# Copying a head's accumulators in two halves, and spreading the chunks of maxima around the value products

### What is the reference?

```python
q_pool = q.reshape(B, H, S // 2, 2, D).mean(axis=3)
scores = (1.0 / np.sqrt(D)) * np.matmul(q_pool, k.transpose(0, 1, 3, 2))
scores = scores - np.max(scores, axis=-1, keepdims=True)
attn = np.exp(scores)
attn = attn / (np.sum(attn, axis=-1, keepdims=True) + 1e-09)
x = np.matmul(attn, v)            # transposed and reshaped to [1152, 512]
h = x @ moe_w_in                  # 512 -> 2048
x = (h * np.tanh(softplus(h))) @ moe_w_out
h = x @ moe2_w_in
x = np.where(h > 0, h, np.exp(np.minimum(h, 0)) - 1) @ moe2_w_out
```

### What does the change do?

The copy of `po` becomes two copies, one for each half of the queries, with a semaphore each; the first value product of a head waits for the first, and its second half for the second. The tables of chunks change for heads 1, 2 and all later ones; the chunks of a head stay 15 (16 in head 2).

```diff
-FIRST_CHUNKS = (<head 0>,
-  ((1, 0), (2, 0), (2, 0), (1, 0), (1, 1), (2, 1), (1, 0), (1, 0), (2, 0)),
-  ((2, 1), (2, 0), (1, 0), (1, 0), (1, 1), (1, 0), (1, 1), (1, 0), (2, 1)))
-CHUNKS = ((2, 0), (1, 0), (2, 0), (0, 0), (2, 0), (2, 0), (2, 0), (2, 0), (2, 0))
+FIRST_CHUNKS = (<head 0, the same>,
+  ((1, 0), (2, 0), (2, 0), (1, 1), (1, 0), (1, 1), (1, 1), (1, 0), (1, 1)),
+  ((1, 1), (1, 1), (1, 1), (1, 0), (1, 1), (1, 1), (1, 0), (1, 1), (1, 1)))
+CHUNKS = ((1, 1), (1, 0), (1, 1), (1, 0), (1, 1), (1, 1), (1, 1), (1, 0), (1, 1))
 SPLIT_PLACE = (2, 1, 0, 1, 2, 1, 1, 2, 1)
...
             def pv(n, kt):
                 if kt == 0:
-                    wait(pe, o_copied, n)
+                    wait(pe, o_half, n)
...
                 for half in range(2):
+                    if kt == 0 and half:
+                        wait(pe, o_copied, n)
...
-                act.activation(halves(o_rows[:, o_slot(n), :]), po[:, :, 0:HQ], ACT.Copy).then_inc(o_copied, 1)
+                for half, done in enumerate((o_half, o_copied)):
+                    act.activation(o_rows[:, o_slot(n), half * HQ:half * HQ + HQ], po[:, half, 0:HQ],
+                                   ACT.Copy).then_inc(done, 1)
```

More of the change, by code:

```diff
@@ L24 @@
 EARLY_SPLIT = 2
-FIRST_CHUNKS = (((2, 0), (3, 2), (0, 1), (0, 1), (1, 0), (1, 1), (0, 0), (2, 0), (2, 1)), ((1, 0), (2, 0), (2, 0), (1, 0), (1, 1), (2, 1), (1, 0), (1, 0), (2, 0)), ((2, 1), (2, 0), (1, 0), (1, 0), (1, 1), (1, 0), (1, 1), (1, 0), (2, 1)))
-CHUNKS = ((2, 0), (1, 0), (2, 0), (0, 0), (2, 0), (2, 0), (2, 0), (2, 0), (2, 0))
+FIRST_CHUNKS = (((2, 0), (3, 2), (0, 1), (0, 1), (1, 0), (1, 1), (0, 0), (2, 0), (2, 1)), ((1, 0), (2, 0), (2, 0), (1, 1), (1, 0), (1, 1), (1, 1), (1, 0), (1, 1)), ((1, 1), (1, 1), (1, 1), (1, 0), (1, 1), (1, 1), (1, 0), (1, 1), (1, 1)))
+CHUNKS = ((1, 1), (1, 0), (1, 1), (1, 0), (1, 1), (1, 1), (1, 1), (1, 0), (1, 1))
 SPLIT_PLACE = (2, 1, 0, 1, 2, 1, 1, 2, 1)
@@ L150, in build @@
         pl_vec, pl_pool = sem("pl_vec"), sem("pl_pool")
-        pv_done, o_copied = sem("pv_done"), sem("o_copied")
+        pv_done, o_half, o_copied = sem("pv_done"), sem("o_half"), sem("o_copied")
         x_ready, xh_done, xl_done = sem("x_ready"), sem("xh_done"), sem("xl_done")
```

### Where does the old version spend its time?

The page is one execution under the profiler, slowest core; times in us unless marked ns, Lnnn a source line. Parts: engine busy times, 40 slices in busy tenths (PEclk is TensorE's granted clock), DMA queues, the critical chain, the costliest instruction groups (busy, mean ns, idle before and its releaser), DMA issues.

```text
span 658.2 us, 12301 instructions
## 1 busy us (share of the span) xinstructions
PE 649.8 (99%) x4028; PEld 639.9 (97%) x4028; DVE 407.6 (62%) x642; ACT 396.4 (60%) x740; POOL 401.7 (61%) x354
## 2 busy tenths in 40 slices
PE   8899999999999999999999999999999999999998
PEld 7799999999999999999999999999999999999997
DVE  8787888888888854878698758884433232223222
ACT  6888899898989887667365447764433222222220
POOL 6677797979798783989645456986344322222221
PEclk9999999999999999999999999999999999999999
DMA  6656577676566511313100001222222010001001
GB/s 174 185 155 180 168 195 189 183 212 171 161 187 187 138 45 42 98 50 80 49 0 0 0 18 47 81 65 64 65 65 65 17 48 0 0 0 48 1 1 48
DMA packets 35365, 57.32 MB, mean 87 GB/s; under 512 B 7467, under 2 KB 12662, under 8 KB 35318
## 3 DMA queue, kind: packets, MB, share of 16 engines
q1 hardware_dynamic: 35318, 56.72, 30.5%
HBM read 33.29 MB, written 2.40 MB: 54 GB/s over the span
## 4 chain that ended last, share of the span: by engine, by line
PE 95%; DVE 1%; ACT 1%; DMA 1%; SPq 1%; issue 1%; POOL 0%; DVEq 0%; ACTq 0%
PE pH L586 10%; PE py L601 10%; PE py L602 10%; PE pH L587 10%; PE pH L585 10%; PE py L600 10%; PE pm L500 6%; PE po L529 6%; PE ps L514 6%; PE po L530 5%; PE po L531 5%; PE ps L515 5%; DVE part_max L862 1%; PE po L465 1%; DMA k_pack<-kP 1%
## 5 line engine op out<-in xcount | busy, mean ns | idle before, releaser
L1140 POOL TENSOR_TENSOR gl<-fg,gh 128x384 fp32r<-128x384 f32 x96 | 97.4, 1015 | 161.9 <-ACT gh L794 158.5
L971 DVE RECIPROCAL fr<-fd 128x384 f32<-128x384 f32 x48 | 122.5, 2551 | 19.3 <-ACT fd L779 18.2
L868 DVE TENSOR_REDUCE part_max<-pm 128x1 f32<-128x384 f32 x225 | 115.7, 550 | 21.1 <-PE pm L500 20.3
L586 PE MATMUL pH<-xl,win_h 128*128 (+1 forms) x384 | 128.3, 334 | 0.0
L587 PE MATMUL pH<-xh,win_l 128*128 (+1 forms) x384 | 128.3, 334 | 0.0
L585 PE MATMUL pH<-xh,win_h 128*128 (+1 forms) x384 | 128.3, 334 | 0.0
L602 PE MATMUL py<-gh,wout_l 128*128 128x384 f32 x384 | 128.3, 334 | 0.0
L600 PE MATMUL py<-gh,wout_h 128*128 128x384 f32 x384 | 128.3, 334 | 0.0
L601 PE MATMUL py<-gl,wout_h 128*128 128x384 f32 x384 | 128.3, 334 | 0.0
L1073 POOL TENSOR_TENSOR pl<-p,ph 128x576 fp32r<-128x576 f32 x64 | 91.3, 1433 | 39.2 <-ACT p L703 38.5
L697 ACT ACTIVATE ph<-ps 128x576 fp32r<-128x576 f32 x144 | 93.5, 650 | 27.0 <-PE ps L515 23.6
(11 more groups left out here) (86 smaller groups left out, 1256.5 us busy)
## 6 DMA issues: line engine op xcount, KB each, us to landing
kh<-k_hi SPq DMA_DIRECT2D x58, 144.0 KB, 3.3
w_raw<-w_in SPq DMA_DIRECT2D x32, 256.0 KB, 2.9
w_raw<-w_out SPq DMA_DIRECT2D x32, 256.0 KB, 2.6
q_raw<-qT SPq DMA_DIRECT2D x16, 288.0 KB, 3.0
k_pack<-kP SPq DMA_DIRECT2D x16, 288.0 KB, 3.2
v_raw<-v SPq DMA_DIRECT2D x16, 288.0 KB, 3.5
kl<-k_pack SPq DMA_DIRECT2D x32, 144.0 KB, 2.4
q<-q SPq DMA_DIRECT2D x16, 144.0 KB, 2.4
```

The source lines that it names most:

```text
L586: pe.matmul(out, hi, xb, start=False, stop=False)
L868: dve.tensor_reduce(part_max[:, par, j:j + 1], pm[:, at % 2, 0:MC], AX.X, ALU.max).then_inc(m_read, 1)
L971: dve.reciprocal(fr[:, b, :], fd[:, b, :]).then_inc(r_ready, 1)
```

### How long did it take before?

| | |
|---|---|
| median of 3 runs | 659.61 us (659.25 to 659.75) |
| the profiled execution | 660.25 us, span 658.2 us |
| TensorE busy | 649.8 us (99%) |
| VectorE, ScalarE, GpSimd busy | 407.6, 396.4, 401.7 us |
| granted TensorE clock | 1.00 |
| attention stage | to about 259 us |
| from 120 to 140 us: PE, DVE, ACT, POOL busy | 20.00, 17.00, 18.11, 17.63 us |

### What was expected?

TensorE was taken to bound the kernel: 659.6 us, less 2 for the halved copies, less 0.6 for one wait saved once, plus 3.5 for new waits, gave about 660.5 us, range 657.0 to 663.5.

### What happened to the run time?

The edit hardly moved the run time (+0.41%).

The change takes 663.0 us (median of 6 runs, 662.43 to 663.51) against 660.06 us before (six runs, among them the three whose median was 659.61): ratio 1.0041, 95% interval 1.0028 to 1.0054. It is slower, by about 2.7 us.

The account below looks back on a forecast made before the run.

Parts of the forecast that it names:

- the copies in halves: At each head's first value product: the wait for the 0.65 us copy shrinks, credited 0.15 us a head, 2 us in all.
- one long wait: The 0.80 us wait of a chunk behind the split begun at 67.60 us; its pair goes, saving about 0.6 us once.
- new waits: Lone chunks behind value products, read only after VectorE's split: 0.3 us a head, 13 times, near 3.5 us.
- two stalls of about 0.17 us: After steps 5 and 8 of every head, the next late chunk wants its bank about 0.17 us before its release.
- the forecast's strongest rival: Late chunks find their banks just free, the copy's wait is pure gain: about 657.3 us; faster by over 0.2% given 0.33.
- the second half would just be ready: At a head's first value products: the second half, needed three matmuls or 0.39 us later, should just be copied.
- two times 0.43: ScalarE's two copies of `po`, one for each half of the queries, estimated at 0.43 us each.
- 0.3 us in 13 heads: Net loss per head: 0.4 us of stalls less 0.1 us for pairs that stalled on each other, 13 times.
- The 0.1 us a head behind the turn of the row maxima: Delay in every head behind VectorE's transposes of the finished maxima, about 0.1 us, counted within 0.4 us a head.
- the list of what is added: Costs of the new chunk order: two stalls and a delay behind the row maxima's turn in each head, near 3.5 us.
- The forecast's ground: In heads 3 to 15, TensorE's neighbouring matmuls start 0.13 us apart, almost without idle time; at most about 4 us winnable.

### Why was the prediction right in direction and short in size?

The forecast was 660.5 us, a little slower, within 657.0 to 663.5 us; 663.0 us was measured. It came from 659.6 us, less 2 us for the copies in halves, less 0.6 us for one long wait, plus 3.5 us for new waits: a rise of 0.9 us, where about 2.7 us was measured. That the time fell inside the range, 0.5 us from its end, is owed to the width of the range; the sum left one cause out.

A few words first. A chunk is one matmul of 384 columns for the row maxima of a following head, which one reduction on VectorE reads; it lies in one of two banks, so a chunk needs the reduction of the chunk two before it. A late chunk stands after the value products of its step (a head has nine steps). The split is VectorE's subtraction of 0.76 us that makes a low part, and the turn is its transposing of a head's finished maxima.

**The larger cause of the slowdown is the one forecast: late chunks that VectorE reads behind its split.** In steps 5 and 8 the late chunk is read only after the split, and the late chunk of the following step finds its bank occupied: 0.17 us in step 6 and 0.13 us in step 0 of a head, 3.56 us over heads 3 to 14. The forecast had two stalls of about 0.17 us. With VectorE's split put behind the late chunk in these two steps and nothing else changed, these waits went to zero and the kernel took 660.7 us, 2.3 us less than with the change. So the forecast's strongest rival, that the late chunks find their banks just free, did not come about.

**The copies in halves save nearly what was credited.** The forecast gave 2 us. With the copies alone the kernel took 658.31 us, ratio 0.9978 (0.9969 to 0.9988), about 1.5 us less than before by the ratio and 1.8 us by the medians: the 0.13 us wait in each of heads 4 to 14 went, 1.44 us, and 0.25 us in head 15. That the second half would just be ready was right: its copy ends 0.30 us after the first half's, and its product comes three matmuls, 0.39 us, later. The two copies take 0.71 us together, against 0.65 us for the whole, not the 0.86 us of two times 0.43.

**The one long wait went, as forecast:** 0.79 us at the start of head 3, where 0.6 us was credited.

**The 3.5 us for new waits was met in part by luck.** The forecast's own terms, 0.3 us in 13 heads, make 3.9 us and not 3.5; without them its sum is 657.0 us, not the 657.3 us that it gave for the rival. Measured were 3.56 us for the stalls (11 heads in step 6, 12 in step 0), plus 1.02 us more ahead of the scores (1.47 us against 0.45), less 1.09 us for pairs of chunks in step 5 that no longer stalled on each other: 3.5 us. The 0.1 us a head behind the turn of the row maxima was meant for the chunks; the waits that appeared stood ahead of the scores, and only those in step 5 have the turn in front of them. With the chunk of step 3 taken away these were gone, though the turn stayed where it was.

**The step that failed is the list of what is added: it held only waits on VectorE, and put transfers at nothing.** The new table also puts a chunk into step 3, which had none, and that chunk is the first of the head after next, which needs that head's queries and keys from transfers. It waited in heads 5, 7 and 11 of the profile for 0.33, 1.25 and 0.44 us, 2.0 us together, about as much as the rise fell short; each time it started 0.14 us after the last transfer had landed. With only a chunk moved from step 7 to step 3 of the kernel before, it waited in heads 5, 7, 11 and 13, and the time rose to 661.62 us, ratio 1.0021 (1.0011 to 1.003). With the chunk of step 3 of the change moved to step 8 instead, these waits were gone, the late chunk of step 0 nearly stopped waiting, and the kernel took 659.86 us, 3.1 us less than the change.

The trace of the kernel before could have told: in those four heads, and in no other, the chunk started less than a step's 1.64 us after the last landing (1.05 to 1.38 us). Why it is odd heads was not tested; in the order of SyncE's transfers, every second pass has those of the row sums' reciprocals ahead of the queries of a head, and these are the passes that serve the odd ones.

How the two causes add up stays open. Where the bank waits were taken away, the chunk of step 3 waited 2.9 us in the profile instead of 2.0, which would give part of the gain back, but that is one profile each. Over the four profiles that had the wait it came to between 2.0 and 3.7 us, always in some of the same four heads. Both cures together were not run.

The forecast's ground, that starts are to be compared and not busy times, held. TensorE shows 99% busy in both profiles. The view of waits names, from 69 to 250 us, five waits of a chunk's weight load, 2.4 us together, four of them put down to a reduction, though the longest of these (1.2 us) ended with the transfer; the spacing shows 5.6 us at the chunks and 7.3 us in all. The Trainium skill, page "Perfetto Trace Analysis", section "Tensor Engine Instruction (MATMUL, LD_WEIGHTS)", says that a matmul's row starts at its prefetch and that its end is estimated, not observed. The traces agree in so far as 288-column matmuls have rows of 0.29 us though they follow each other every 0.13 us; that the ends are estimates no run here shows.

### What carries over to other kernels?

When an in-order engine drains two banks for TensorE, look at what stands between its reads: a drain placed behind an operation that has to wait for a third engine holds the bank for that wait as well, and swapping the two can cost nothing (here the split started at the same 122.24 us either way). When work is moved to an earlier place, list all that it depends on, transfers too: a chunk that opens a new head's operands is not like its neighbours, and the trace of before tells how long ago they had landed when it started. And take a change with two parts apart: here one part gained 0.22% and the other lost about 0.6%, and the copies alone, at 658.31 us, were the fastest of all the kernels run.

### What did the hardware show that was not expected?

Two ScalarE copies of 128x288 take 0.407 us each but 0.71 us back to back, 0.10 us less than their sum, so that halving a 0.65 us copy cost 0.06 us, not the 0.2 us reckoned. The Trainium skill, page "ScalarE: Activation LUTs", section "What ACT_TABLE_LOAD costs", gives 186 ns plus 0.833 ns an element for an instruction with immediate scale and bias, and says that neighbours overlap by about 93 ns; from these an estimate is 0.43 us for one and 0.76 us for the two, which the traces undercut a little.

Issuing one transfer took 0.58 us in one kernel and 1.94 us in the other for the same copy of queries in the same head; what made it drag no run shows. The long issue is not what decides the wait: with the split put behind the late chunk, the longest wait for such a transfer, 1.37 us in head 11, came after an issue of 0.60 us.
